# The experts' h tiles transposed by VectorE and through memory, the first products issued two tiles ahead

**Profile.** One profiled execution on the slowest core, in us unless ns is written; L12 is line 12 of the kernel. 1 busy time (PEld: TensorE's weight loads), 2 busy tenths in 40 slices (PEclk: granted clock), 3 DMA queues, 4 the chain that ended last, 5 costly groups with the idle time before them and its releaser, 6 DMA issues. The chain is left out here.

```text
span 986.7 us, 19282 instructions
## 1 busy us (share of the span) xinstructions
PE 969.8 (98%) x5928; PEld 790.3 (80%) x5929; DVE 642.2 (65%) x1095; ACT 584.3 (59%) x1250; POOL 466.2 (47%) x496
## 2 busy tenths in 40 slices
PE   7999999999999999999999999999999999999997
PEld 5787777888888888788888888887888888888886
DVE  4787788867876787687768778864633634536332
ACT  5899778766766776676767767842523424325221
POOL 2696355444564465447445645633333333335332
PEclk8999999999999999999999999999999999999999
DMA  8999613940792097029200121204741511511111
GB/s 295 341 398 380 251 43 125 365 153 1 242 355 87 0 344 253 0 88 351 73 0 32 40 89 43 75 22 147 218 148 47 213 45 45 206 45 42 33 43 37
DMA packets 60191, 141.02 MB, mean 143 GB/s; under 512 B 6695, under 2 KB 12455, under 8 KB 60144
## 3 DMA queue, kind: packets, MB, share of 16 engines
q1 hardware_dynamic: 51120, 119.06, 34.7%
q0 software_dynamic: 8720, 21.31, 7.0%
q10 hardware_dynamic: 304, 0.04, 0.0%
HBM read 68.85 MB, written 72.32 MB: 143 GB/s over the span
## 5 line engine op out<-in xcount | busy, mean ns | idle before, releaser
L533 PE MATMUL PS<-xs,weights 128*128 (+1 forms) x1152 | 280.8, 392 | 0.0
L1512 POOL TENSOR_TENSOR g_lo<-g_sb,g_hi 128x512 fp32r<-128x512 f32 x96 | 124.9, 1301 | 263.8 <-ACT g_hi L1000 263.8
L533 PEld LDWEIGHTS PS<-xs,weights 128*128 128x128 f32 x1152 | 213.7, 188 | 43.9
L692 PE MATMUL PS<-weights,g_hi 128*128 128x512 f32 x768 | 238.0, 391 | 1.5 <-POOL g_lo L1512 0.9
L692 PEld LDWEIGHTS PS<-weights,g_hi 128*128 128x128 f32 x768 | 143.1, 188 | 35.1 <-issue 3.1
L692 PE MATMUL PS<-weights,g_lo 128*128 128x512 f32 x384 | 149.5, 389 | 0.0
L981 ACT ACTIVATE b_ln<-PS,cf 128x512 f32<-128x512 f32 x96 | 66.0, 687 | 130.7 <-PE PS L533 130.4
L567 PE MATMUL PS<-weights,xg_hi 128*128 (+1 forms) x432 | 136.1, 396 | 2.1 <-DVE xg_lo L1169 1.6
L576 PE MATMUL PS<-weights,h_hi 128*128 (+1 forms) x432 | 133.5, 390 | 1.4 <-DVE h_lo L1184 1.4
L1515 POOL TENSOR_TENSOR den<-den,b_r 128x512 f32<-128x512 f32 x96 | 128.0, 1333 | 3.7 <-ACT b_r L1008 3.4
L1220 DVE SCALAR_TENSOR_TENSOR den<-den,b_r 128x512 f32<-128x512 f32 x96 | 66.0, 688 | 76.6 <-POOL den L1515 76.5
(11 more groups left out here) (215 smaller groups left out, 1519.8 us busy)
## 6 DMA issues: line engine op xcount, KB each, us to landing
rows_by_expert<-pad_rows SPq DMA_DIRECT2D x16, 1799.0 KB, 20.9
e_raw<-w_exp SPq DMA_DIRECT2D x34, 512.0 KB, 6.1
qk<-qk_all SPq DMA_DIRECT2D x32, 420.0 KB, 5.9
rows_by_expert<-pad_rows SPq DMA_DIRECT2D x8, 1542.0 KB, 20.7
vw<-v_all SPq DMA_DIRECT2D x32, 384.0 KB, 6.0
rows_by_expert<-pad_rows SPq DMA_DIRECT2D x8, 1285.0 KB, 18.8
w_raw<-w_mlp SPq DMA_DIRECT2D x16, 512.0 KB, 6.2
pad_rows<-rows_by_expert POOLq DMA_DIRECT2D x100, 64.0 KB, 2.2
```

What stands on the lines that cost most here:

```text
L533: last = pe.matmul(PS[:, H_BANK + f % 2, :], w[:, wp], rhs, start=k == 0, stop=k == 3 * KT - 1)
L692: last = pe.matmul(PS[:, ACC_BANK + s, :], gp[:, f % 2, s * P:(s + 1) * P], w[:, wp], start=f == 0 and k == 0, stop=f == FT - 1 and k == 2)
L1512: pool.tensor_tensor(g_lo[:, q], g_sb[:], g_hi[:, q].bitcast(F32), ALU.subtract).then_inc(g_lo_done, 1)
```

**Timings so far.**

- median of three runs: 986.93 us
- profiled execution: 988.54 us, span 986.7 us
- TensorE (PE) busy: 969.8 us, 98% of the span
- VectorE (DVE) busy: 642.2 us, 65%
- ScalarE (ACT) busy: 584.3 us, 59%
- GpSimd (POOL) busy: 466.2 us, 47%
- PE waiting, from 700 us to the end: 2.8 us in 5 waits
- mean rate of the DMA: 143 GB/s

**Computes.**

```python
def _moe2_ref(x, w_gate, w1, w2):          # x [3072, 512], w1 [8, 512, 1024], w2 [8, 1024, 512]
    ...
    expert_idx = np.argmax(logits, axis=1)
    ...
    gate_w = probs[np.arange(N), expert_idx]
    for e in range(E):
        mask = expert_idx == e
        if not mask.any():
            continue
        xe = x[mask]
        h = np.maximum(xe @ w1[e], 0.0)
        ye = h @ w2[e]
        out[mask] = gate_w[mask, None] * ye
```

**Patch.**

`h_sb` now takes h before the relu. VectorE copies each half of the first product out of PSUM with a transpose inside blocks of 32x32 (`turn_h`). GpSimd writes the tile to memory in one DMA (`write_h`) and reads it back in four, so that the blocks themselves change places (`read_h`). ScalarE applies the relu while making `h_hi`, and VectorE makes `h_lo` in four instructions. `h_t`, the buffer that is read into, is single. The first product runs two tiles ahead of the second. VectorE finishes the results of tile t-1 in the pass of tile t; GpSimd sends them after it has issued the read of h of tile t+1. The split of an expert's weights is cut into two halves around the pass's other work. Cut to its core:

```diff
-                pe.wait_ge(relu_done, t)
+                pe.wait_ge(h_turned, t * 2 - 5)
                 pe.wait_ge(e_lo_done, upto(e_lo_done, order * WCH - WCH // 2))
                 half_product(off, 0, range(0, 6))
                 pe.wait_ge(xg_lo_done, t * 2 + 2)
-                half_product(off, 0, range(6, 12))
+                half_product(off, 0, range(6, 12)).then_inc(half_done, 1)
+                pe.wait_ge(h_turned, t * 2 - 4)
                 half_product(off, 1).then_inc(w1e_done, 1)
...
+            first_product(3)
+            second_product(1, 0, range(7, EKT)).then_inc(w2e_done, 1)
+
+            def finish_tile(t):
+
+                order, off = load_sched(pe, R_ORD, t, 1, E), load_sched(pe, R_OFF, t, 0, WCH)
+                pe.wait_ge(y_done, upto(y_done, t))
+                pe.wait_ge(e_lo_done, upto(e_lo_done, order * WCH))
+                pe.wait_ge(h_lo_done, upto(h_lo_done, t * 2 + 2))
+                second_product(t, off).then_inc(w2e_done, 1)
+
             before_last, last_tile = tiles_less(pe, 2), tiles_less(pe, 1)
             with pe.Fori(2, before_last) as t:
-
-                pe.wait_ge(relu_done, t + 1)
-                pe.wait_ge(h_lo_done, upto(h_lo_done, t * 2))
-                transpose_h(t)
-                first_product(t + 1)
-                order, off = load_sched(pe, R_ORD, t, 1, E), load_sched(pe, R_OFF, t, 0, WCH)
-                pe.wait_ge(h_lo_done, upto(h_lo_done, t * 2 + 2))
-                pe.wait_ge(y_done, upto(y_done, t))
-                pe.wait_ge(e_lo_done, upto(e_lo_done, order * WCH))
-                second_product(t, off).then_inc(w2e_done, 1)
-
-            t = before_last
-            pe.wait_ge(relu_done, t + 1)
-            pe.wait_ge(h_lo_done, upto(h_lo_done, t * 2))
-            transpose_h(t)
-            first_product(last_tile)
-            order, off = load_sched(pe, R_ORD, t, 1, E), load_sched(pe, R_OFF, t, 0, WCH)
-            pe.wait_ge(h_lo_done, upto(h_lo_done, t * 2 + 2))
-            pe.wait_ge(y_done, upto(y_done, t))
-            pe.wait_ge(e_lo_done, upto(e_lo_done, order * WCH))
-            second_product(t, off).then_inc(w2e_done, 1)
-
-            t = last_tile
-            pe.wait_ge(relu_done, t + 1)
-            pe.wait_ge(h_lo_done, upto(h_lo_done, t * 2))
-            transpose_h(t)
-            order, off = load_sched(pe, R_ORD, t, 1, E), load_sched(pe, R_OFF, t, 0, WCH)
-            pe.wait_ge(y_done, upto(y_done, t))
-            pe.wait_ge(e_lo_done, upto(e_lo_done, order * WCH))
-            pe.wait_ge(h_lo_done, upto(h_lo_done, t * 2 + 1))
-            second_product(t, off, range(0, 4))
-            pe.wait_ge(h_lo_done, upto(h_lo_done, t * 2 + 2))
-            second_product(t, off, range(4, EKT)).then_inc(w2e_done, 1)
+                first_product(t + 2)
+                finish_tile(t)
+            finish_tile(before_last)
+            finish_tile(last_tile)
...
+                if not isinstance(t, int) or t > 2:
+                    act.wait_ge(w1e_done, t)
...
+            def halves(t):
+
+                upper_x(t + 2)
+                act.wait_ge(w2e_done, upto(w2e_done, t))
+                upper_h(t)
 
             act.wait_ge(sched_ready, 1)
             last_tile = tiles_less(act, 1)
+            landed = tiles_less(act, 2) * 64
             with act.Fori(2, last_tile) as t:
-                act.wait_ge(w2e_done, upto(w2e_done, t))
-                upper_h(t)
                 nxt = load_sched(act, R_SPLIT, t, 0, E - 1)
                 with act.If(nxt > 0):
-                    split_expert(nxt)
-                relu(t + 1)
-                upper_x(t + 2)
+                    act.wait_ge(w1e_done, t)
+                    split_expert(nxt, range(0, KT))
+                    halves(t)
+                    split_expert(nxt, range(KT, WCH))
+                with act.Else():
+                    halves(t)
             act.wait_ge(w2e_done, upto(w2e_done, last_tile))
-            upper_h(last_tile)
+            upper_h(last_tile, landed)
...
+                if not early_tile(t):
+                    act.wait_ge(h_in, landed if landed is not None else t * 64 - 64)
+                    for c in range(2):
+                        act.activation(hi[:, 4 * c:4 * c + 4].rearrange("p k (i b) -> p k i b", i=4),
+                                       h_t[:, :, c].rearrange("p i k b -> p k i b"), ACT.Relu).then_inc(h_hi_done, 1)
+                    return
...
+                if not early_tile(t):
+                    dve.wait_ge(h_hi_done, t * 2 + 2)
+                    for i in range(4):
+                        tokens = slice(32 * i, 32 * i + 32)
+                        last = dve.scalar_tensor_tensor(lo[:, :, tokens], h_t[:, i].rearrange("p c k b -> p (c k) b"), 0.0,
+                                                        hi[:, :, tokens].bitcast(F32), ALU.max, ALU.subtract)
+                    last.then_inc(h_lo_done, 2)
+                    return
...
+            def turn_h(t):
+
+                parts = h_sb[:].rearrange("p (j c n) -> p j c n", j=4, c=2)
+                if not isinstance(t, int) or t > 2:
+                    dve.wait_ge(h_out, t * 16 - 32)
+                for c in range(2):
+                    if c == 0:
+                        dve.wait_ge(half_done, t - 1)
+                    else:
+                        dve.wait_ge(w1e_done, t + 1)
+                    dve.transpose(parts[:, :, c].rearrange("p j (k b) -> p j k b", k=4),
+                                  PS[:, c, :].rearrange("p (k j a) -> p j k a", k=4, j=4)).then_inc(h_turned, 1)
...
+            def turns(t):
+
+                turn_x(t + 2)
+                turn_h(t + 1)
+                lower_x(t + 2)
+                finish(t - 1)
+                lower_h(t)
+
             last_tile = tiles_less(dve, 1)
             with dve.Fori(2, last_tile) as t:
-                lower_h(t)
-                turn_x(t + 2)
                 nxt = load_sched(dve, R_SPLIT, t, 0, E - 1)
                 with dve.If(nxt > 0):
-                    split_expert(nxt)
-                lower_x(t + 2)
-                finish(t)
+                    split_expert(nxt, range(0, KT))
+                    turns(t)
+                    split_expert(nxt, range(KT, WCH))
+                with dve.Else():
+                    turns(t)
+            finish(tiles_less(dve, 2))
...
+            def write_h(t):
+
+                pool.wait_ge(h_turned, t * 2 - 2)
+                pool.sem_inc(h_go, 1)
+                to = h_dram[t] if isinstance(t, int) else h_dram[bass.ds(t, 1)].rearrange("o p n -> (o p) n")
+                pool.dma_start(to, h_sb[:]).then_inc(h_out, 16)
+
+            def read_h(t):
+
+                pool.wait_ge(h_out, t * 16 - 16)
+                if not isinstance(t, int):
+                    pool.wait_ge(h_lo_done, upto(h_lo_done, t * 2))
+                pool.sem_inc(h_go, 1)
+                parts = h_dram[t:t + 1] if isinstance(t, int) else h_dram[bass.ds(t, 1)]
+                for j in range(4):
+                    pool.dma_start(h_t[32 * j:32 * j + 32].rearrange("a i c k b -> a i (c k b)"),
+                                   parts[:, :, 256 * j:256 * (j + 1)].rearrange("o (i a) n -> (o a) i n", a=32)).then_inc(h_in, 16)
+
             keep_meta(3)
             pool.wait_ge(sched_ready, 1)
             fetch_rows(4)
-            send_y(1)
+            write_h(2)
+            read_h(2)
             last_tile = tiles_less(pool, 1)
             with pool.Fori(2, last_tile) as t:
                 keep_meta(t + 2)
                 fetch_rows(t + 3)
-                land_y(t - 1)
-                copy_idx(t)
+                write_h(t + 1)
+                land_y(t - 2)
+                copy_idx(t - 1)
+                read_h(t + 1)
                 pool.drain()
-                send_y(t)
-            land_y(last_tile - 1)
+                send_y(t - 1)
+            before_last = tiles_less(pool, 2)
+            land_y(tiles_less(pool, 3))
+            copy_idx(before_last)
+            send_y(before_last)
+            land_y(before_last)
             finish_y(last_tile, True)
```

More of the change, by code:

```diff
@@ L194, in build @@
     tiles_dram = rows_dram.rearrange("(t p) n -> t p n", p=P)
+    h_dram = nc.dram_tensor("h_by_quadrant", [TMAX, P, EF], F32, kind="Internal").ap()
     with ExitStack() as ctx:
@@ L294, in build @@
         with ExitStack() as ph:
+            sb("below_ht", [P, 2 * KT * P + (WCH - 1) * CW + 3 * EF + DM], F32, ph)
+            h_t = sb("h_t", [P, 4, 2, 4, 32], F32, ph)
+        with ExitStack() as ph:
             sb("below_h1", [P, 2 * KT * P + (WCH - 3) * CW], F32, ph)
@@ L348, in build @@
         w2e_done, gate_copied, y_done = sem("w2e_done", 1), sem("gate_copied"), sem("y_done", 1)
+        half_done, h_turned, h_out, h_in = sem("half_done"), sem("h_turned"), sem("h_out"), sem("h_in")
+        h_go = sem("h_go")
         last_y, idx_s_copied, y_stored, rows_go = sem("last_y"), sem("idx_s_copied"), sem("y_stored"), sem("rows_go")
```

(42 more changed lines are left out.)

**After the run.** New time over old: 1.111, so slower.

The changed kernel takes 1096.15 us (median of four runs, 1094.61 to 1099.93) against 986.93 us: 1.111 times the time before, with an interval of 1.107 to 1.116. That is 109 us slower, where 1001 us was forecast.

What follows compares the result with a forecast made beforehand. A ring through GpSimd, 12.2 us a turn, was to replace TensorE as bound: 987 + 10 (25 passes) + 6 (weight splits) + 4 (end) = 1007 us; slack and overlapping addressing made 1001 us likeliest, range 972 to 1017 us.

Steps and rivals of the forecast that it cites:

- TensorE without a gap bounds the loop: Loop before the change: TensorE's pass takes 11.78 us, 10.99 for the two products; removing the transposes gives at most 20 us.
- a ring through GpSimd: Loop: reading h for t+1 waits through VectorE on GpSimd's earlier work; 25 passes lose 10 us.
- a turn of this ring takes 12.2 us: Loop: sum of GpSimd's issues, send, fetches, write and index copy, VectorE's work and handoffs; above 10.99 and 11.78.
- a start of about 0.4: In the ring, ahead of GpSimd's send (itself 1.0 us): about 0.4 us.
- the 1.2 us until the first row fetch: In the ring, after GpSimd's metadata (0.2 us): 1.2 us before the first of its row fetches.
- splitting an expert's weights costs 1.5 us each: VectorE, four times eight steps of 1.2 us, now partly inside the ring: 1.5 us each, 6 us charged.
- the two tiles of slack at the start: Loop start: the ring starts with two tiles of slack; with possibly overlapping addressing, reason to take 1001 instead of 1007 us.
- the end costs 4 us: Last two tiles: single h buffers idle TensorE about 2.5 us before each, 5 us less old wait 1.2; 4 charged.
- The strongest way to the other side: Shorter h issues and addressing: ring below 11 us, TensorE bound, 20 us back less 9, 976 us; faster by over 1%: 0.20.

**Why the prediction was wrong.**

**The main cause of the 109 us is GpSimd's drain between the issue of the read of h and the send of the results.** With this drain left out and nothing else changed, the kernel took 1026.07 us instead of 1096.15. The drain waits until GpSimd's transfers in flight have landed. Before the change it stood in a time when GpSimd waited for results anyway: from 700 us on, GpSimd waited 130 us for VectorE's scaled results ahead of its sends. The change puts the four reads of h right in front of the drain and puts the drain into a ring of waits that sets the pass. The gap ahead of the send, 0.3 us without the drain, is 3.6 us with it in a quiet pass and 6.7 to 8.2 us where weight loads slow the reads down.

**That TensorE without a gap bounds the loop and the transposes cost 0.79 us a pass: right for the kernel before, and a little too small.** With the drain left out and the send put ahead of the read, TensorE again worked through quiet passes without a gap, in 10.88 us against 11.78 before.

**That a ring through GpSimd would replace TensorE as the bound: right, and it was the reason to forecast a slower kernel.** The read of h for the next tile waits for the lower part of this one, that for the scaling, that for the index copy, and that for GpSimd's send, fetches and write. In the changed kernel, from 680 us to the end, VectorE waits 231 us for the index copy and TensorE 91.5 us for the lower part of h.

**That a turn of this ring takes 12.2 us: wrong in one term, and this is the step that failed.** It takes 15.0 us. The sum gave the send "a start of about 0.4" us; measured are 3.6 in a quiet pass. The other terms hold together, at 11.4 us against 11.8: with the drain left out the turn is 11.67 us, 0.3 of them ahead of the send. (One was misread without harm: the 1.2 us until the first row fetch was a wait for VectorE in the kernel before, and is 0.84 us in the changed one.) The drain stands in the kernel as an unchanged line, and the sum has no term for it. The trace of before held the hint. Its GpSimd sends, from 700 us on, had 12.5 us of idle time put down to "issue" and not to VectorE:

```profile
L1546 POOL DMA_INDIRECT out<-y_sb,idx_s x25 | 25.8, 1032 | 142.6 <-DVE y_sb L1196 130.1 <-issue 12.5
```

They lie in two passes. One of them, VectorE and GpSimd in the timeline of the kernel before:

```profile
700.79 0.75 DVE L1196 TENSOR_SCALAR y_sb<-PS,gate_s 128x512 f32<-128x512 f32 x1 [3.26 <-PE PS L576]
705.16 1.04 POOL L1546 DMA_INDIRECT out<-y_sb,idx_s  x1 [5.95 <-issue]
```

The results were ready at 701.54 and sent 3.6 us later, where a quiet pass took 0.9 us. Weights were being loaded then; that these held the row fetches in flight, and the drain with them the send, is what the runs suggest, but it was not tested in the kernel before. It cost little there, as TensorE waited only 2.8 us in all from 700 us on.

**That splitting an expert's weights costs 1.5 us each: too small.** With the drain left out, the 22 turns from the scaling of tile 2 to that of tile 24 take 281.25 us, 24.5 more than 22 quiet ones; before the change they took 262.03 us, 2.7 more. The difference is 5.5 us for each of four experts. Part is VectorE's splits inside the ring (4.7 us for the fourth expert, when nothing is loaded), part the landing of h behind the weight loads; how much each was for the others was not taken apart. Before the change neither cost TensorE more than a part of these 2.7 us.

**That the two tiles of slack at the start would save time: wrong.** From the scaling of tile 0 to the start of the second product of tile 2 the changed kernel needs 28.6 us instead of 19.6, and the same 28.5 and 28.8 in the two runs without a drain. Of the 9.0 us, 5.4 are one first product more ahead of it, which is missing at the end in return, and 3.0 are a wait for the lower part of h. The lead was used up at once: ahead of the second product of tile 3 TensorE waits 6.5 us, and 0.8 with the drain left out.

**That the end costs 4 us, 2.5 us of waiting before each of the last two second products less an old wait of 1.2: right in kind, too small in size.** Their rows in the changed kernel:

```profile
1073.83 1.22 PE L582 MATMUL PS<-weights,h_hi 128*128 x2 [7.63 <-DVE h_lo L1190]
...
1085.81 1.21 PE L582 MATMUL PS<-weights,h_hi 128*128 x2 [4.60 <-DVE h_lo L1190]
```

That is 12.2 us instead of 5, since no first product is left to hide the waits and the drain lengthens them: with the drain left out they are 5.96 and 2.92 us, and 2.89 and 2.93 with the send put ahead of the read as well, near the estimate.

**The strongest way to the other side, a ring below 11 us and 976 us in all,** did not come. Even with the drain left out and the send ahead of the read, where the ring turned in 10.7 us, the start, the passes with weights and the end kept the kernel at 1013 us. The whole account of the 109 us: 70 are the drain, 13 the place of the send in the ring without it, and 26 the rest, net of what the transposes give back.

**What to carry to other kernels.**

Before DMA issues are added to an engine's queue, read every unchanged barrier between them: in this kernel the drain cost about as much as the transfers put in front of it took to land, and next to nothing where the engine would have waited anyway. If it has to stay, put it where the engine idles: moving GpSimd's drain from behind the read of h to ahead of it gave back 62 us of 109. When a change adds a dependency through another engine, write down the ring that it closes and price each gap in it from the trace, idle time put down to "issue" above all; that GpSimd is only 48% busy here says nothing about a ring that passes through it. And when a change moves work into another pass, choose the marks between which stretches are compared on the engine whose work stays in place.

**What the runs showed of the hardware.**

In these traces GpSimd's drain ends about 1 us after the last of its DMAs in flight has landed (the send follows 1.3 to 1.4 us after the landing, of which 0.3 is there without a drain), and a second one behind it adds nothing measurable (1097.5 against 1096.15 us). The rows of the DMA issues don't show when data land: four reads are listed as 2.38 us of work, and the data land 2.7 to 2.9 us after each issue. The Trainium skill, "Perfetto Trace Analysis", section "DMA Instruction — SWDGE (GPSIMD)", says that the profiler's end of such an instruction is the end of descriptor generation and not of the transfer. The trace agrees.

The write of a whole h tile, 512 KB, lands 2.9 us after its issue, and a read of 128 KB, one of four issued in a row, 2.8 us. The Trainium skill, "DMA: Bandwidth & Descriptors", section "Anatomy of one DMA — SWDGE (gpsimd) path", gives 2.0 us plus the bytes at 436 GB/s, which is 3.2 and 2.3 us as an estimate; the trace agrees for a quiet stretch to half a us. While an expert's weights come in, the same reads took up to 7.3 us.

TensorE's granted clock was lower where it had waited: 0.83 on average between 700 and 730 us, when it was busy 19.95 of 30 us, and 0.95 between 1030 and 1060 us, where 1.0 is the 2.4 GHz level and the lower level is 1.2 GHz. Matmuls of the second product with the upper part of h took 465 ns in the mean instead of 389, and TensorE's busy time is 18 us longer than before in spite of the transposes that are gone. In the quiet passes this cost nothing: they took 15.0 us whether the next wait for h was 3.8 us, or 2.2 us behind a second product at the lower clock. At the end it did: the last second product, with a wait of 4.6 us ahead of it and a granted clock of 0.68, took 8.2 us up to the scaling, against 5.8 before the change at 1.0.

One thing stays open. In both kernels without a drain 7.3 and 7.7 us pass between the end of the last issue and the end of the span, in all others, the kernel before included, 2.2 to 2.7 us. No run here tells why. Up to the last issue the drain therefore costs some 5 us more than the 70 us between the two times.
